# The 32nd largest key from larger and smaller halves of pairs, and a mask by a leaky relu, in a fused attention and MoE kernel

## The edit

- VectorE lays the larger and the smaller of each pair of keys (key i and key i + 288) side by side. The 32 largest of the larger half come by four rounds, the 16 largest of the smaller half by two; the 32nd of all is the largest of: the 32nd of the larger list, and the 16 minima of the smaller list with the larger list's 31st, 30th and so on.
- The scores are scaled when they are copied. ScalarE subtracts the 32nd largest and multiplies what is negative by 2^90, in one leaky relu; GpSimd's subtraction (`exponent`) is gone.
- `p_sb` has four buffers instead of three. The max and min of the next duo stand within the search of the present one.
- The orders of TensorE, ScalarE, GpSimd and of the loads are new, and the reciprocals stand elsewhere.

```diff
-XS, PS_, TS, LISTS = 3, 3, 4, 2
-INVERSE_AT = (30, 26, 32, 32)
-PER = 14
+XS, PS_, TS, LISTS = 3, 4, 4, 2
+INVERSE_AT = (49, 49, 51, 51)
+PER = 22
...
-                               ps_s[:, t, :, 0:HALF], ACT.Copy).then_inc(x_copied, 1)
-            def penalty(s, t):
...
-                act.activation(p_sb[:, s % PS_, t, :], x_sb[:, s % XS, t, :], ACT.Relu,
-                               bias=limit[:, s % TS, t:t + 1], scale=-BLOW_UP).then_inc(penalty_ready, 1)
+                               ps_s[:, t, :, 0:HALF], ACT.Copy, scale=SCALE).then_inc(x_copied, 1)
+            def drop(s, t):
...
+                act.wait_ge(bounds_ready, 2 * s + 2)
+                act.activation(p_sb[:, s % PS_, t, :], x_sb[:, s % XS, t, :], ACT.Prelu,
+                               bias=neg_kth[:, s % TS, t:t + 1], scale=1.0, alpha=BLOW_UP).then_inc(arg_ready, 1)
...
+            def larger(s):
...
+                    dve.wait_ge(pT_ready, 2 * (s - PS_) + 2)
+                dve.wait_ge(x_copied, 2 * s + 2)
+                x = x_sb[:, s % XS, :, :]
+                dve.tensor_tensor(p_sb[:, s % PS_, :, 0:HALF], x[:, :, 0:HALF], x[:, :, HALF:S],
+                                  ALU.max).then_inc(found, 1)
+            def smaller(s):
...
+                dve.tensor_tensor(p_sb[:, s % PS_, :, HALF:S], x[:, :, 0:HALF], x[:, :, HALF:S],
+                                  ALU.min).then_inc(found, 1)
+            def best(s, t, half, r, n, after):
...
+                dve.max(top[:, s % LISTS, t, at:at + EIGHT],
+                        p_sb[:, s % PS_, t, HALF * half:HALF * half + HALF]).then_inc(found, 1)
+            def strike(s, t, half, r, n, after):
...
+                left = p_sb[:, s % PS_, t, HALF * half:HALF * half + HALF]
...
+                dve.match_replace(out=left, in_to_replace=top[:, s % LISTS, t, at:at + EIGHT],
+                                  in_values=left, imm_value=NEG).then_inc(found, 1)
+            def meet(s):
...
+                dve.tensor_tensor(lists[:, :, TOPK:TOPK + REST], lists[:, :, TOPK:TOPK + REST],
+                                  lists[:, :, TOPK - 2:TOPK - 2 - REST:-1], ALU.min).then_inc(found, 1)
+            def threshold(s):
...
+                dve.tensor_reduce(kth[:, s % TS, :], top[:, s % LISTS, :, TOPK - 1:TOPK + REST], AX.X,
+                                  ALU.max).then_inc(found, 1)
...
             def topk(s):
...
+                best(s, 0, 0, 0, 2, 0)
...
+                best(s, 1, 0, 3, 21, 19)
+                larger(s + 1)
+                meet(s)
+                smaller(s + 1)
+                threshold(s)
...
-            def exponent(s, t):
...
-                pool.tensor_tensor(p, x_sb[:, s % XS, t, :], p, ALU.subtract).then_inc(arg_ready, 1)
+            def bounds(s):
...
+                pool.tensor_tensor(shift[:, s % TS, :], kth[:, s % TS, :], top[:, s % LISTS, :, 0],
+                                   ALU.subtract).then_inc(bounds_ready, 1)
+                pool.tensor_scalar(neg_kth[:, s % TS, :], kth[:, s % TS, :], -1.0, None, ALU.mult).then_inc(bounds_ready, 1)
```

More of the change, by code:

```diff
@@ L9 @@
 ACT = mybir.ActivationFunctionType
+AX = mybir.AxisListType
 P = 128
@@ L35, with step_at @@
 KS, QS = 4, 3
-XS, PS_, TS, LISTS = 3, 3, 4, 2
-INVERSE_AT = (30, 26, 32, 32)
-PER = 14
+XS, PS_, TS, LISTS = 3, 4, 4, 2
+INVERSE_AT = (49, 49, 51, 51)
+PER = 22
+REST = TOPK // 2
+STEPS = 24
+LAST = B * H * S // (2 * P) - 1
+def step_at(s, n):
+    if n < 2:
+        return n + 1 if s == 0 else STEPS * s - 1 + 2 * n
+    if s == LAST:
+        return STEPS * s + 1 + n
+    return STEPS * s + (n + 1 if n < 22 else 2 * n - 20)
 BLOW_UP = 2.0 ** 90
@@ L54 @@
 FIRST_ROUND = -2
+FIRST_Q = 10
 NW = FF // 2
@@ L138, in program @@
         p_sb = sb("p_sb", [P, PS_, 2, S])
-        top = sb("top", [P, LISTS, 2, TOPK])
-        limit = sb("limit", [P, TS, 2])
-        neg_max = sb("neg_max", [P, TS, 2])
+        top = sb("top", [P, LISTS, 2, TOPK + REST])
+        neg_kth = sb("neg_kth", [P, TS, 2])
+        shift = sb("shift", [P, TS, 2])
+        kth = sb("kth", [P, TS, 2])
         denom = sb("denom", [P, TS, 2])
@@ L179, in program @@
         x_copied = sem("x_copied")
-        top8_ready = sem("top8_ready")
         found = sem("found")
-        limit_ready = sem("limit_ready")
-        negmax_ready = sem("negmax_ready")
-        penalty_ready = sem("penalty_ready")
+        bounds_ready = sem("bounds_ready")
         arg_ready = sem("arg_ready")
@@ L262, in load_q, with next_q @@
                 sp.dma_start(q_sb[:, s % QS, :], q_in[s, :, :]).then_inc(q_loaded[s % QS], 16)
+            def next_q(s):
+                if s >= FIRST_Q:
+                    load_q(s)
             def load_w(c):
@@ L297, in store @@
             def store(m):
+                if not in_blocks(m):
+                    return
                 sp.wait_ge(y_copied, m + 1)
@@ L344, in _ @@
             load_in(7)
-            for m in range(BLOCKS + 1):
-                next_v(4 * m + 2)
-                load_q(4 * m + 10)
+            for m in range(FIRST_ROUND, BLOCKS + 1):
                 next_k(4 * m + 7)
[L349 to L355, removed]
+                next_q(4 * m + 11)
                 next_v(4 * m + 4)
                 next_v(4 * m + 5)
-                load_q(4 * m + 13)
+                next_q(4 * m + 12)
+                next_k(4 * m + 9)
+                next_q(4 * m + 13)
+                next_q(4 * m + 14)
+                next_v(4 * m + 6)
+                next_v(4 * m + 7)
+                next_k(4 * m + 12)
+                store(m)
                 next_k(4 * m + 10)
@@ L512, in _ @@
             for m in range(FIRST_ROUND, BLOCKS + 1):
-                transposes(4 * m + 3)
                 values(4 * m + 2)
+                scores(4 * m + 7)
                 low_w(12 * m + 15)
                 values(4 * m + 3)
-                scores(4 * m + 7)
+                low_w(12 * m + 16)
+                low_w(12 * m + 17)
                 down(m - 1, 2)
-                low_w(12 * m + 16)
+                up(m, 0)
                 transposes(4 * m + 4)
-                up(m, 0)
-                low_w(12 * m + 17)
-                scores(4 * m + 8)
                 up(m, 1)
-                low_w(12 * m + 18)
-                transposes(4 * m + 5)
                 down(m - 1, 3)
                 turn(m, 0)
+                scores(4 * m + 8)
+                turn(m, 1)
+                values(4 * m + 4)
+                low_w(12 * m + 18)
                 low_w(12 * m + 19)
                 low_w(12 * m + 20)
-                turn(m, 1)
+                transposes(4 * m + 5)
+                up(m, 2)
                 scores(4 * m + 9)
                 low_w(12 * m + 21)
+                up(m, 3)
                 low_w(12 * m + 22)
[L537 to L541, removed]
+                down(m, 0)
                 transposes(4 * m + 6)
-                low_w(12 * m + 24)
-                down(m, 0)
                 turn(m, 2)
                 turn(m, 3)
+                low_w(12 * m + 23)
+                values(4 * m + 5)
+                low_w(12 * m + 24)
                 scores(4 * m + 10)
+                down(m, 1)
                 low_w(12 * m + 25)
-                down(m, 1)
+                transposes(4 * m + 7)
                 low_w(12 * m + 26)
@@ L595, in exp @@
                 p = p_sb[:, s % PS_, t, :]
-                act.activation(p, p, ACT.Exp, bias=neg_max[:, s % TS, t:t + 1], scale=SCALE,
+                act.activation(p, p, ACT.Exp, bias=shift[:, s % TS, t:t + 1], scale=1.0,
                                accum_out=denom[:, s % TS, t:t + 1]).then_inc(exp_ready, 1)
@@ L662, in _ @@
             for m in range(FIRST_ROUND, BLOCKS + 1):
+                copy_g(m - 1, 3)
+                split_w(12 * m + 14)
+                copy_x(4 * m + 6, 0)
+                copy_x(4 * m + 6, 1)
                 exp(4 * m + 4, 0)
+                split_w(12 * m + 15)
+                drop(4 * m + 4, 1)
+                copy_low(12 * m + 13)
+                copy_pT(4 * m + 3, 0)
+                copy_pT(4 * m + 3, 1)
+                exp(4 * m + 4, 1)
+                split_w(12 * m + 16)
@@ L664, in _ @@
+                split_in(8 * m + 7)
+                copy_low(12 * m + 14)
                 split_in(8 * m + 10)
-                exp(4 * m + 4, 1)
+                copy_low(12 * m + 15)
+                copy_x(4 * m + 7, 0)
+                split_w(12 * m + 17)
                 split_in(8 * m + 11)
-                split_w(12 * m + 16)
                 copy_xT(m)
-                copy_x(4 * m + 7, 0)
-                penalty(4 * m + 5, 0)
+                split_w(12 * m + 18)
+                drop(4 * m + 5, 0)
@@ L671, in _ @@
+                drop(4 * m + 5, 1)
                 copy_x(4 * m + 7, 1)
[L672 to L675, removed]
+                copy_low(12 * m + 16)
+                exp(4 * m + 5, 0)
+                copy_low(12 * m + 17)
                 copy_pT(4 * m + 4, 0)
```

(149 more changed lines are left out.)

9 lines of the change are left out of this document (removed).

## The computation

```python
# q, k, v: (4, 8, 576, 64)
scores = (1 / sqrt(64)) * matmul(q, k.transpose(0, 1, 3, 2))
kth = np.partition(scores, -32, axis=-1)[..., -32:-31]      # 32nd largest of 576
scores = np.where(scores >= kth, scores, -1e9)
attn = np.exp(scores - max(scores))
attn = attn / (sum(attn) + 1e-9)
x = matmul(attn, v)                    # then (4 * 576, 512), heads side by side
# x: (2304, 512), w_in: (512, 2048), w_out: (2048, 512)
h = x @ w_in
g = h * tanh(log1p(exp(h)))            # h itself for the softplus above 20
y = g @ w_out
```

## Baseline

| | before |
|---|---|
| time, median of 3 | 759.39 us (758.76 to 759.92) |
| span of the profiled execution | 754.7 us |
| TensorE (PE) busy | 714.8 us, 95% |
| VectorE (DVE) busy | 699.2 us, 93% |
| ScalarE (ACT) busy | 583.9 us, 77% |
| GpSimd (POOL) busy | 541.1 us, 72% |
| DMA, share of 16 engines | 13.9% for the largest queue |

### Its profile

How to read it: one execution, slowest core, us unless ns; L and a number is a source line. 1 busy time by engine, 2 the same in 40 slices (tenths; PEclk the granted TensorE clock), 3 DMA queues, 4 the chain that set the end, 5 groups by cost and what they waited for, 6 DMA issues and landing times.

```text
span 754.7 us, 14092 instructions
## 1 busy us (share of the span) xinstructions
PE 714.8 (95%) x4952; PEld 560.2 (74%) x4952; DVE 699.2 (93%) x1512; ACT 583.9 (77%) x975; POOL 541.1 (72%) x698
## 2 busy tenths in 40 slices
PE   5687999999999999999999999999999999999998
PEld 2254778777878778787878787877787878787886
DVE  6999999999999999999999999999999999999400
ACT  4898877878878878787878787878787878787831
POOL 2777677868686868777776767686768686868743
PEclk9889999999999999999999999999999999999999
DMA  8531000031220000101110000012122000000000
GB/s 272 176 120 50 8 8 22 8 119 43 91 79 22 9 22 8 53 20 41 54 43 7 22 8 9 22 39 88 43 91 79 19 11 19 12 15 1 15 15 14
DMA packets 23397, 33.93 MB, mean 45 GB/s; under 512 B 2592, under 2 KB 11808, under 8 KB 23328
## 3 DMA queue, kind: packets, MB, share of 16 engines
q1 hardware_dynamic: 23328, 33.04, 13.9%
HBM read 28.31 MB, written 4.72 MB: 44 GB/s over the span
## 4 chain that ended last, share of the span: by engine, by line
PE 64%; POOL 18%; DVE 6%; issue 5%; ACT 4%; DMA 2%; SPq 0%; POOLq 0%; ACTq 0%
PE ps_u L461 17%; PE ps_y L503 10%; PE ps_u L466 8%; PE ps_s L411 7%; PE ps_s L392 6%; PE ps_y L507 5%; PE ps_o L439 5%; POOL p_sb L839 4%; PE ps_u L492 4%; POOL p_sb L854 4%; DVE p_sb L772 3%; POOL xT_lo L807 3%; POOL g_lo L822 3%; DVE top L779 2%; ACT x_sb L578 1%
## 5 line engine op out<-in xcount | busy, mean ns | idle before, releaser
L779 DVE MAX8 top<-p_sb 128x8 f32<-128x576 f32 x432 | 303.1, 741 | 0.0
L839 POOL TENSOR_TENSOR p_sb<-x_sb,p_sb 128x576 f32<-128x576 f32 x144 | 202.6, 1430 | 30.6 <-ACT p_sb L587 30.2
L772 DVE MATCH_REPLACE8 p_sb<-top,p_sb 128x576 f32<-128x576 f32 x288 | 211.0, 738 | 0.0
L854 POOL TENSOR_SCALAR p_sb<-p_sb,recip 128x576 f32<-128x576 f32 x144 | 106.6, 752 | 43.7 <-DVE recip L742 43.3
L503 PE MATMUL ps_y<-w_hi,g_hi 128*128 128x512 f32 x288 | 119.4, 415 | 0.0
L461 PE MATMUL ps_u<-win_hi,xT_hi 128*128 128x512 f32 x288 | 117.5, 408 | 0.3 <-ACT raw L650 0.3
L610 ACT ACTIVATE pT<-ps_s 128x512 f32<-128x512 f32 (+1 forms) x144 | 85.7, 650 | 41.5 <-PE ps_s L411 41.5
L578 ACT ACTIVATE x_sb<-ps_s 128x576 f32<-128x576 f32 x144 | 87.4, 645 | 37.5 <-PE ps_s L392 32.8
L503 PE MATMUL ps_y<-w_lo,g_hi 128*128 128x512 f32 x288 | 113.0, 392 | 0.0
L461 PE MATMUL ps_u<-win_lo,xT_hi 128*128 128x512 f32 x288 | 112.7, 391 | 0.0
L596 ACT ACTIVATE p_sb<-p_sb,neg_max 128x576 f32<-128x576 f32 x144 | 110.6, 769 | 0.4
(11 more groups left out here) (57 smaller groups left out, 987.2 us busy)
## 6 DMA issues: line engine op xcount, KB each, us to landing
v_sb<-v_in SPq DMA_DIRECT2D x32, 320.0 KB, 4.1
k_sb<-k_in SPq DMA_DIRECT2D x16, 288.0 KB, 3.6
q_sb<-q_in SPq DMA_DIRECT2D x69, 64.0 KB, 1.8
y_out<-y_sb SPq DMA_DIRECT2D x16, 256.0 KB, 2.0
g_tok<-w_in SPq DMA_DIRECT2D x5, 512.0 KB, 3.4
raw<-w_out SPq DMA_DIRECT2D x10, 256.0 KB, 3.4
pT<-w_in SPq DMA_DIRECT2D x3, 512.0 KB, 5.1
y_sb<-w_out SPq DMA_DIRECT2D x6, 256.0 KB, 2.6
```

The lines of the kernel that those rows point to most:

```text
L772: dve.match_replace(out=left[:, t, :], in_to_replace=best[:, t, EIGHT * r:EIGHT * r + EIGHT], in_values=x[t] if r == 0 else left[:, t, :], ...
L779: dve.max(best[:, t, EIGHT * r + EIGHT:EIGHT * r + 2 * EIGHT], left[:, t, :]).then_inc(found, 1)
L839: pool.tensor_tensor(p, x_sb[:, s % XS, t, :], p, ALU.subtract).then_inc(arg_ready, 1)
L854: pool.tensor_scalar(p, p, recip[:, s % TS, t:t + 1], 1.0, ALU.mult, ALU.mult).then_inc(p_ready, 1)
```

## Forecast, written ahead of the run

VectorE set the pace before; after the change TensorE was to be the bound at 38.0 us a block. Some 10 us from TensorE's idle time plus 2 to 3 from quicker filling gave 747 us, range 739 to 764.

## On the chip

Run time went down by 1.6%.

The kernel after the change takes 746.16 us (median of four, 745.99 to 746.20), the kernel before 759.08 us in the same comparison (757.75 to 759.92): a ratio of 0.9837, 95% interval 0.9817 to 0.9857.

The account below looks back on a forecast made before the run.

Parts of the forecast that it names:

- The sum for VectorE: VectorE's search for the 32nd largest: 9.3 us a pair of tiles instead of 9.7, 37.2 us a block.
- TensorE as the next bound, worth about 10 us: Settled part: TensorE at 38.0 us a block becomes the bound; its 5.4 us per 280 us stretch give some 10 us.
- The 2 to 3 us from quicker filling: Filling at the start: six pairs of tiles, each 0.4 us quicker on VectorE, give 2 to 3 us more.
- The number itself: Whole kernel: 747 us forecast, with a chance of 0.72 for faster by over 0.2%.
- The leaky relu and the end: ScalarE's leaky relu costs the relu's 771 ns; the last 54 us stay TensorE's, 51.34 busy, and change little.
- The other side: passes with two operands that wait for GpSimd: VectorE's max, min, meeting steps and GpSimd's passes wait 0.7 us a pair: near 780 us; any slowdown over 0.2%: chance 0.22.
- The subtraction that leaves GpSimd brings little itself: GpSimd loses 202.6 us of subtraction: little gain itself, but a shorter chain to the transposes, helping remove TensorE's 0.78 us stop.

## Afterwards

### Why the prediction was right

The main cause: in the kernel before, VectorE was full with the search for the 32nd largest (280.00 of 280.00 us busy) and set a block at 38.8 us; its MAX8 took 741 ns on average against 0.73 us for a single one, so that record was work and not waiting. The search in halves needs 37.3 us a block, and TensorE, with 38.2 us, sets the pace without a stop. Three runs show it. With VectorE's work cut further by some 3.6 us a block the time stayed at 746.6 us. With 12 of TensorE's matmuls a block left out it fell to 727.8 us. With the old search put back into the new kernel it rose to 754.4 us, a block again took 38.8 us, and VectorE was 82% of the chain that ended last. The shorter search brings this only together with the lighter mask and the new orders, as the last two points tell.

The points of the prediction, one by one:

- *The sum for VectorE.* I said 9.3 us a pair of tiles instead of 9.7, from half the keys costing 0.36 us and two extra passes of 0.66 us. The trace shows 9.33 us from one max pass (the larger of each pair of keys) to the next, unless that pass is held up. The 0.06 us of fixed cost, read from how little a reciprocal delays its successor, was good enough.
- *TensorE as the next bound, worth about 10 us.* Right. TensorE's work is 714.8 us before and after; in the 560 settled us its idle time went from 10.83 us to none, and the profiled spans differ by 10.5 us. I took 38.0 us a block for TensorE; it is 38.2.
- *The 2 to 3 us from quicker filling.* This term did not come. VectorE is ahead at first (its sixth search is done at 64.9 us instead of 66.4), but TensorE gains nothing by it: its idle time in the first 120 us was 24.95 us before and is 26.04 us after, and with VectorE made still shorter the time did not fall.
- *The number itself owes something to luck.* The timed difference, 12.9 us, is larger than that of the profiled spans, 10.5, and the rest goes with the clock granted to TensorE, which the sum did not have. All four executions of the kernel after show a mean granted clock of 0.995. Of 21 executions of the kernel before that were timed beside the experiments, the only one at 0.995 took 756.3 us, 10.1 more than the kernel after; the eight at 0.984 to 0.986 took 757.9 to 760.4 us. In the profiled executions the clock differs in the first 60 us, with 0.89 before and 0.94 after. Which part of the change does this was not tested. So 747 came out close although the filling brought nothing.
- *The leaky relu and the end.* Both as predicted: the leaky relu takes 774 ns where the relu took 771, and TensorE is busy for 50.88 of the last 54 us, before for 51.34.
- *The other side: passes with two operands that wait for GpSimd.* I gave this as the strongest way to a slower kernel, near 780 us, if it cost 0.7 us a pair of tiles. The waiting is real, but it is smaller and fell into spare time. The max pass takes 0.73 us alone and 1.5 to 1.75 us once a block, ending about 0.6 us after GpSimd's pass. The Trainium skill, page "SBUF — State Buffer", section "Summary: rules for kernel authors", says that of a VectorE instruction with two SBUF inputs and a GpSimd operation that reads SBUF, the second to issue is blocked fully until the first has finished. The trace of the kernel after agrees for VectorE, 1.67 us instead of 0.73 behind a pass of GpSimd; with the short search and the light mask in the old orders GpSimd's pass was the one held, 2.62 us instead of 1.29, and for longer than this rule says, as told at the end. Why it costs nothing here: the hold-up of 0.9 us a block is what is left between VectorE's 37.3 and TensorE's 38.2 us. When TensorE was made shorter the long pass vanished (mean 755 ns instead of 937). GpSimd's pass follows TensorE's results, and VectorE runs up against it once a block and is held there. That VectorE would wait elsewhere without it is likely, as it did when its work was cut (26.57 us idle in 280), but no run takes the hold-up alone away.
- *The subtraction that leaves GpSimd brings little itself.* This step was wrong, or at least too simple. I judged it by VectorE's short waits for GpSimd in the kernel before. That holds while the search is long: with the old search, the lighter mask, four buffers and the new orders together brought 3.5 us. With the short search it does not. With the subtraction put back into the new kernel the time was 845.7 us, with no engine full and waits in a ring: GpSimd for the relu, VectorE for the denominators, TensorE for the normalised keys. The shorter search alone, in the old kernel with its subtraction, took 802.0 us, and with the lighter mask too 769.2 us. These orders were not tuned anew, so the subtraction might cost less in another; that was not tried.
- *What I left out: the new orders.* I took them as given and gave them no term. With the short search and the light mask in the old orders the kernel took 769.2 us, and with the reciprocals too as in the new kernel 776.1 us, slower than the 757 to 758.5 us of the kernel before. A settled block took 38.9 and 39.4 us there instead of 38.2, and the filling was longer. The new orders are a condition for the gain. What in the old orders costs the time, of ScalarE's, GpSimd's, TensorE's and the loads', was not separated.

How the 12.9 us divide cannot be told by adding parts: the old search in otherwise the new kernel is worth a gain of 3.5 us, the new search in the old kernel a loss of 43.5 us. The change works as a whole. The 3.5 us do not lie in the settled pace, which is 38.8 us there. One piece of them is seen at the end: VectorE waits for the last denominators 8.39 us in the kernel before and 6.75 us with the old search but no subtraction. Another goes with the granted clock: at 0.995 the two kernels took 756.3 and 754.4 us, one execution each.

### What to carry to other kernels

When two engines are both near full, take the one that is exactly full, price its new work by start-to-start times of its instructions, and bound the gain by what the second engine has idle in the same stretch. A faster leader gains that only if the chain through the other engines delivers at the new pace. Low mean busy shares of the helpers do not show that it does: GpSimd had 46% and ScalarE 75% with the short search and the light mask in the old orders, where the kernel took 776.1 us, and with the new orders it took 746.2. A full bar can also hide waiting, so compare the longest and the median duration of the same instruction before calling an engine the bound.

### What was not expected of the hardware

VectorE's wait while GpSimd's two-operand pass runs shows as a longer instruction and not as idle time: in the kernel after, VectorE reads 280.00 of 280.00 us busy with 0.9 us a block of hold-up in it. And GpSimd's pass, once behind, stayed behind for three VectorE instructions in a row. In the run with the short search and the light mask in the old orders it began at 442.54 us, VectorE's max, meeting and min passes ran from 442.51 to 444.01, and it ended at 445.16, 1.15 us after the last of them, where it takes 1.29 us alone.
